# Local attention on stacked 128-row tiles with zero-padded operands, pooled probabilities scaled on ScalarE

### What is the reference?

```python
q_d = q.reshape(B, H, Sd, 4, D).mean(axis=3)          # k_d, v_d alike
out_up = np.repeat(sm_attn(q_d, k_d, v_d), 4, axis=2)
mask = np.abs(pos[:, None] - pos[None, :]) < 4
scores = np.where(mask, scale * np.matmul(q, k.transpose(0, 1, 3, 2)), -1e9)
out_local = np.matmul(softmax(scores), v)
attn = out_up + out_local
x = _moe_ref(attn, moe_phi, moe_w1, moe_w2)           # 32 slots, soft dispatch and combine
out = _moe2_ref(x, moe2_w_gate, moe2_w1, moe2_w2)     # dense: 8 experts, Sinkhorn weights
```

### Which lines change?

Local scores: q stays as two heads on 128 partitions and is the stationary operand; k is held twice, once with head 0 in rows 0-63 and zeros below, once with head 1 in rows 64-127 and zeros above, so that one matmul of 128 rows gives a block's scores for both heads. Local values: two quads are stacked in one 128-row operand; the windows of v lie at slots by the parity of the quad with the other rows zero, the turned probabilities in two halves with the other rows zero, and one matmul gives two quads of one head. A pair then has 24 matmuls for scores and 24 for values, in place of 48 and 48. The split of each into a first and a second part goes. The zeros are written once at the start. The multiplication of the pooled probabilities moves from GpSimd to ScalarE, as four copies with a scale for each partition. The transfers of q, k and the windows of v are cut into parts, the buffers are two deep (three and four before), the turning of the local probabilities is two instructions, and VectorE and ScalarE take the local part of a round ahead of the pooled one.

```diff
-NQK, NVW, NVR, NQP, NVP, NSM, NPT, WARM = 3, 4, 2, 2, 3, 3, 2, 2
+NQK, NVW, NVR, NQP, NVP, NSM, NPL, NPT, WARM = 2, 2, 2, 2, 3, 3, 2, 2, 2
...
-    qk = sb(first, "qk", [P, NQK, 2 * KAT])
+    qk = sb(first, "qk", [P, NQK, 3, KAT])
...
-    vwin = sb(attn, "vwin", [P, NVW, NB, P])
+    vwin = sb(attn, "vwin", [P, NVW, 2, NB, P])
...
-    pl = sb(attn, "pl", [P, NSM, 2 * NB, BK])
+    pl = sb(attn, "pl", [P, NPL, 2 * NB, BK])
...
-    plT = sb(attn, "plT", [P, NPT, 2 * NB, BK])
+    plT = sb(attn, "plT", [P, NPT, 2 * NB, 2, BK])
...
-            e.dma_start(qk[:, n, :], qk_d[i, :, :]).then_inc(qk_in[n].sem, 16)
...
+            e.dma_start(qk[:, n, 0, 0:S], q_d[i, :, :]).then_inc(qk_in[n].sem, 16)
+            for hd in range(2):
+                rr = slice(DH * hd, DH * (hd + 1))
+                e.dma_start(qk[rr, n, 1 + hd, EDGE:EDGE + S], k_d[i, rr, :]).then_inc(qk_in[n].sem, 16)
...
+        def load_vwin(i):
+            m = i % NVW
             if i >= NVW:
                 on.wait_ge(pv_done, i - NVW)
-            e.dma_start(vwin[:, m, :, :], vwin_d[i, :, :, :]).then_inc(vwin_in[m].sem, 16)
+            for j in range(QUADS):
+                kk = slice(BK * j, BK * (j + 1))
+                e.dma_start(vwin[kk, m, j % 2, :, :], vwin_d[i, kk, :, :]).then_inc(vwin_in[m].sem, 16)
...
-            on.wait_ge(qk_in[n], i)
...
-            e.tensor_tensor(qk_half[:, :, :, :], tokens[:, :, :, 0:2], tokens[:, :, :, 2:4],
-                            ALU.add).then_inc(qk_halved.sem, 1)
-            on.wait_ge(qk_halved, i)
+            halves = [(qk[:, n, 0, 0:S], slice(0, P), 0)]
+            halves += [(qk[DH * hd:DH * (hd + 1), n, 1 + hd, EDGE:EDGE + S], slice(DH * hd, DH * (hd + 1)), 1)
+                       for hd in range(2)]
+            for a, (src, rr, which) in enumerate(halves):
+                src = src.rearrange("p (g j) -> p g j", j=POOL)
+                e.tensor_tensor(qk_half[rr, which, :, :], src[:, :, 0:2], src[:, :, 2:4],
+                                ALU.add).then_inc(qk_halved.sem, 1)
+                on.wait_ge(qk_halved, (i, a))
...
-        def normalise_pooled(i):
-            n = i % NSM
-            on.wait_ge(soft, (i, "rec"))
-            e.tensor_tensor(pd[:, n, :, :], pd[:, n, :, :],
-                            pooled_stat[:, n, 2, :].unsqueeze(2).broadcast_to([SPH, 4, SP]),
-                            ALU.mult).then_inc(dprob.sem, 1)
...
-            if r:
-                normalise_pooled(r - 1)
-            if r < PAIRS:
-                pool_v(r)
+            pool_v(r)
...
+        def normalise_pooled(i):
+            n = i % NSM
+            on.wait_ge(soft, (i, "rec"))
+            for m in range(4):
+                got = e.activation(pd[:, n, m, :], pd[:, n, m, :], ACT.Copy,
+                                   scale=pooled_stat[:, n, 2, m:m + 1])
+            got.then_inc(dprob.sem, 1)
...
+        on.wait_ge(ones_set, "ones")
+        for half in range(2):
+            hh = slice(DH * half, DH * (half + 1))
+            e.activation(plT[hh, :, :, 1 - half, :],
+                         ones[hh, 0:BK].unsqueeze(1).unsqueeze(1).broadcast_to([DH, NPT, 2 * NB, BK]), ACT.Copy,
+                         scale=0.0).then_inc(v_zero.sem, 1)
+        for j in range(QUADS):
+            kk = slice(BK * j, BK * (j + 1))
+            e.activation(vwin[kk, :, 1 - j % 2, :, :].rearrange("p n b d -> p n (b d)"),
+                         ones[kk, 0:1].unsqueeze(2).broadcast_to([BK, NVW, NB * P]), ACT.Copy,
+                         scale=0.0).then_inc(v_zero.sem, 1)
...
-                exps_pooled(r)
+                exp_local(r)
             job((r, 1))
...
-                exp_local(r)
+                exps_pooled(r)
...
+            if 0 < r <= PAIRS:
+                normalise_pooled(r - 1)
...
-            e.transpose(plT[:, i % NPT, :, :].rearrange("p b k -> p (b k)"),
-                        pl[:, n, :, :].rearrange("p b k -> p (b k)")).then_inc(soft.sem, 1)
+            on.wait_ge(v_zero, 1)
+            for half in range(2):
+                hh = slice(DH * half, DH * (half + 1))
+                e.transpose(plT[hh, i % NPT, :, half, :], pl[hh, i % NPL, :, :]).then_inc(soft.sem, 1)
...
+        e.memset(qk[:, :, 0, S:KAT], 0.0).then_inc(qk_zero.sem, 1)
+        for hd in range(2):
+            rr = slice(DH * hd, DH * (hd + 1))
+            e.memset(qk[rr, :, 2 - hd, :], 0.0).then_inc(qk_zero.sem, 1)
+            for cols in (slice(0, EDGE), slice(EDGE + S, KAT)):
+                e.memset(qk[rr, :, 1 + hd, cols], 0.0).then_inc(qk_zero.sem, 1)
...
-                max_pooled(r)
+                less_local(r)
...
-                less_local(r)
+                max_pooled(r)
...
-                     mask_b[:, :].unsqueeze(1).broadcast_to([P, 2, NB * BK]), start=True, stop=False)
-            local_scores(at, 0).then_inc(scored_first.sem, 1)
+            local = bank[LOCAL][:, 0:2 * NB * BK]
+            e.matmul(local, ident_b[:, :], mask_b[:, :].unsqueeze(1).broadcast_to([P, 2, NB * BK]),
+                     start=True, stop=False)
+            for g in range(NB):
+                for j in range(QUADS):
+                    n, cc = SQ * j + BQ * g, slice(BK * j, BK * (j + 1))
+                    got = e.matmul(local.rearrange("p (h b k) -> p h b k", h=2, b=NB)[cc, :, g, :], at[:, 0, n:n + BK],
+                                   at[:, 1:3, n:n + BK], start=False, stop=(g == NB - 1), tile_position=(0, BK * j))
+            got.then_inc(scored.sem, 1)
...
-            on.wait_ge(scored_first, i)
-            local_scores(at, 1).then_inc(scored.sem, 1)
...
-        def local_scores(at, hd):
-            rr = slice(DH * hd, DH * (hd + 1))
-            for g in range(NB):
-                for j in range(QUADS):
-                    n, col = SQ * j + BQ * g, BK * (NB * hd + g)
-                    got = e.matmul(bank[LOCAL][BK * j:BK * (j + 1), col:col + BK], at[rr, n:n + BK],
-                                   at[rr, KAT - EDGE + n:KAT - EDGE + n + BK], start=False,
-                                   stop=(hd == 1 and g == NB - 1), tile_position=(DH * hd, BK * j))
-            return got
...
-            on.wait_ge(vwin_in[i % NVW], i)
-            on.wait_ge(soft, (i, "turned"))
+            on.wait_ge(vwin_in[i % NVW], (i, QUADS - 1))
+            on.wait_ge(v_zero, QUADS + 1)
+            on.wait_ge(soft, (i, "turned1"))
             if i:
                 on.wait_ge(x_made, (i - 1, 1))
-            local_values(i, (0, 1)).then_inc(pv_first.sem, 1)
+            for g in range(NB):
+                for par in range(2):
+                    for hd in range(2):
+                        rr = slice(DH * hd, DH * (hd + 1))
+                        e.matmul(bank[MIXED[par]][rr, 0:2 * SQ].rearrange("p (jj c) -> p jj c", jj=2)[
+                            :, :, BQ * g:BQ * (g + 1)], vwin[:, i % NVW, par, g, rr],
+                            plT[:, i % NPT, NB * hd + g, :, 0:BQ], start=True, stop=True, tile_position=(0, DH * hd))
             on.wait_ge(v_pooled, i)
             on.wait_ge(pdT_copied, (i, 1))
             for kh in range(2):
                 for hd in range(2):
                     rr = slice(DH * hd, DH * (hd + 1))
-                    e.matmul(bank[MIXED[0]][rr, UP_AT:UP_AT + SP], v_pool[:, i % NVP, kh, rr],
-                             pdT[:, hd, kh, :], start=(kh == 0), stop=(kh == 1))
-            on.wait_ge(pv_first, i)
-            local_values(i, (2, 3)).then_inc(pv_done.sem, 1)
...
-        def local_values(i, quads):
-            for g in range(NB):
-                for j in quads:
-                    for hd in range(2):
-                        kk, rr = slice(BK * j, BK * (j + 1)), slice(DH * hd, DH * (hd + 1))
-                        col = SQ * (j // 2) + BQ * g
-                        got = e.matmul(bank[MIXED[j % 2]][rr, col:col + BQ], vwin[kk, i % NVW, g, rr],
-                                       plT[kk, i % NPT, NB * hd + g, 0:BQ], start=True, stop=True,
-                                       tile_position=(BK * j, DH * hd))
-            return got
+                    got = e.matmul(bank[MIXED[0]][rr, UP_AT:UP_AT + SP], v_pool[:, i % NVP, kh, rr],
+                                   pdT[:, hd, kh, :], start=(kh == 0), stop=(kh == 1))
+            got.then_inc(pv_done.sem, 1)
...
-    qk = np.zeros((PAIRS, P, 2 * KAT), np.float32)
-    qk[:, :, 0:S], qk[:, :, KAT:KAT + S] = heads_t(q), heads_t(k)
...
-    arrays = {"qk": qk, "vwin": vwin, "vpool": vpool,
+    arrays = {"q": heads_t(q), "k": heads_t(k), "vwin": vwin, "vpool": vpool,
```

More of the change, by code:

```diff
@@ L130, in dense_plan, with program @@
     return plan
-def program(nc, qk_d, vwin_d, vpool_d, wts_d, phi_d, gate_d, ident_d, sel_d, mask_d, out_d):
+def program(nc, q_d, k_d, vwin_d, vpool_d, wts_d, phi_d, gate_d, ident_d, sel_d, mask_d, out_d):
     F32, F32R, BF16 = mybir.dt.float32, mybir.dt.float32r, mybir.dt.bfloat16
@@ L161, in program @@
     prob = sb(whole, "prob", [P, TT + 1, E + 1])
```

(84 more changed lines are left out.)

### Where does the old version spend its time?

How to read it: one execution, slowest core, us unless ns; L and a number is a source line. 1 busy time by engine, 2 the same in 40 slices (tenths; PEclk the granted TensorE clock), 3 DMA queues, 4 the chain that set the end, 5 groups by cost and what they waited for, 6 DMA issues and landing times.

```text
span 1175.7 us, 18610 instructions
## 1 busy us (share of the span) xinstructions
PE 1145.0 (97%) x8155; PEld 900.3 (77%) x8155; DVE 476.5 (41%) x827; ACT 330.9 (28%) x675; POOL 216.1 (18%) x143
## 2 busy tenths in 40 slices
PE   7999998888999999999999999999999999999998
PEld 4767776346788888888888888888888888888887
DVE  5444542428433533353335334433533353335331
ACT  3332332124132322232223223222323142214120
POOL 6535430213011203021101112011201120302000
PEclk8555555997999999999999999999999999999999
DMA  9764524763001100110101010101100110000111
GB/s 300 269 214 162 195 88 191 308 290 144 1 1 72 72 1 6 66 72 1 73 1 72 1 72 1 72 1 72 71 2 1 72 72 1 1 1 25 39 45 54
DMA packets 13953, 93.91 MB, mean 80 GB/s; under 512 B 1840, under 2 KB 2224, under 8 KB 9776
## 3 DMA queue, kind: packets, MB, share of 16 engines
q1 hardware_dynamic: 12864, 78.04, 18.1%
q10 hardware_dynamic: 1008, 14.68, 3.2%
HBM read 88.00 MB, written 4.72 MB: 79 GB/s over the span
## 4 chain that ended last, share of the span: by engine, by line
PE 96%; DVE 2%; ACT 1%; issue 1%; DMA 0%; SPq 0%; DVEq 0%; ACTq 0%
PE banks L1265 23%; PE banks L1267 23%; PE banks L1266 22%; PE banks L1241 6%; PE banks L1055 4%; PE banks L1013 2%; PE banks L1071 2%; PE banks L1044 1%; PE banks L1001 1%; PE banks L1024 1%; PE banks L1148 1%; PE banks L1170 1%; PE banks L1231 1%; PE banks L1232 1%; PE banks L1101 1%
## 5 line engine op out<-in xcount | busy, mean ns | idle before, releaser
L1265 PE MATMUL banks<-w_hi,h_hi 128*128 128x512 f32 x1152 | 455.3, 395 | 1.4 <-DVE acc L936 1.4
L1267 PE MATMUL banks<-w_hi,h_lo 128*128 128x512 f32 x1152 | 452.0, 392 | 0.0
L1266 PE MATMUL banks<-w_lo,h_hi 128*128 128x512 f32 x1152 | 449.4, 390 | 0.0
L920 DVE SCALAR_TENSOR_TENSOR h_lo<-banks,h_hi 128x512 fp32r<-128x512 f32 (+1 forms) x320 | 203.8, 638 | 486.8 <-ACT h_hi L665 486.8
L665 ACT ACTIVATE h_hi<-banks 128x512 fp32r<-128x512 f32 (+1 forms) x320 | 177.9, 556 | 590.3 <-PE banks L1241 590.3
L1267 PEld LDWEIGHTS banks<-w_hi,h_lo 128*128 128x128 f32 x1152 | 216.4, 188 | 51.8
L1265 PEld LDWEIGHTS banks<-w_hi,h_hi 128*128 128x128 f32 x1152 | 216.7, 188 | 48.1 <-DVE acc L936 1.9
L1266 PEld LDWEIGHTS banks<-w_lo,h_hi 128*128 128x128 f32 x1152 | 216.7, 188 | 47.7
L503 POOL TENSOR_TENSOR w_lo<-ring,w_hi 128x2048 fp32r<-128x2048 f32 x15 | 69.1, 4610 | 446.4 <-ACT w_hi L640 446.4
L1241 PE MATMUL banks<-cT,tst 128*128 128x512 f32 (+1 forms) x320 | 120.1, 377 | 1.8 <-DVE h_lo L920 1.7
L510 POOL TENSOR_TENSOR w_lo<-ring,w_hi 128x512 fp32r<-128x512 f32 x36 | 54.6, 1541 | 259.8 <-ACT w_hi L656 259.4
(11 more groups left out here) (140 smaller groups left out, 701.6 us busy)
## 6 DMA issues: line engine op xcount, KB each, us to landing
ring<-in_wts SPq DMA_DIRECT2D x25, 2048.0 KB, 8.0
ring<-in_wts ACTq DMA_DIRECT2D x7, 2048.0 KB, 10.4
qk<-in_qk SPq DMA_DIRECT2D x16, 587.0 KB, 5.0
vwin<-in_vwin SPq DMA_DIRECT2D x16, 384.0 KB, 6.1
vraw<-in_vpool SPq DMA_DIRECT2D x16, 288.0 KB
out<-acc SPq DMA_DIRECT2D x18, 256.0 KB, 2.0
mask<-in_mask SPq DMA_DIRECT2D x1, 96.0 KB, 3.5
ident<-in_ident SPq DMA_DIRECT2D x1, 64.0 KB, 3.3
```

Of the source, the lines that this page charges most:

```text
L920: e.scalar_tensor_tensor(out=h_lo[:, g % 2, f, 0:w], in0=z_bank(g, f)[:, 0:w], scalar=0.0, in1=h_hi[:, g % 2, f, 0:w], op0=ALU.max, op1=AL ...
L1265: e.matmul(b[:, :], h_hi[:, g % 2, f, tile], w2_hi[:, f, :], start=(f == 0), stop=False)
L1266: e.matmul(b[:, :], h_hi[:, g % 2, f, tile], w2_lo[:, f, :], start=False, stop=False)
L1267: got = e.matmul(b[:, :], h_lo[:, g % 2, f, tile], w2_hi[:, f, :], start=False, stop=(f == FT - 1))
```

### How fast was the old version?

| | before |
|---|---|
| median of 3 runs, us | 1176.6 (1169.6 to 1182.44) |
| profiled execution, time, us | 1177.53 |
| profiled execution, span, us | 1175.7 |
| mean granted TensorE clock | 0.914 |
| PE busy | 1145.0 us (97%), 8155 matmul records |
| PEld busy | 900.3 us (77%) |
| DVE / ACT / POOL busy | 476.5 / 330.9 / 216.1 us |
| DMA | 93.91 MB, mean 80 GB/s |

### What was expected?

TensorE's own work was taken to limit the attention stage. Some 28 us less, 5 from the matmuls and 23 from the clock, gave 1149 us, range 1116 to 1174.

### What happened to the run time?

Change in run time: -1.5%.

The kernel after takes 1162.78 us (median of 4, 1155.51 to 1168.06), the kernel before 1178.46 us (median of 4): a ratio of 0.9849, 95% interval 0.9808 to 0.9889, or 15.7 us less. The profiled execution, at 1155.51 us, is the quickest of the four, so differences read from its trace are a little larger: its span is 1153.7 us against 1175.7 us.

The account below looks back on a forecast made before the run.

Parts of the forecast that it names:

- The matmuls themselves: Attention scores and values: halving the matmuls saves little at the low clock, 0.3 us a pair, 5 us in all.
- The weight loads: Values of a pair: two column groups share load time, 57 ns x 48, or 2.75 us, against 2.84 us.
- the strongest way to slower: Values: column groups do not share loads, 5.5 us a pair, adding 40 us: about 1216 us; slower by over 1%: 0.10.
- The clock term: Attention stage: stacked tiles raise TensorE's clock for about a third of 165 us, saving near 42%, 23 us.
- What holds the round below that: Attention rounds: below TensorE's gain, copies and softmax hold the round; what DMA or GpSimd gain counts little.
- The scaling on ScalarE: Attention stage: ScalarE takes over 1.5 us of GpSimd work a pair, in four pieces of about 0.37 us, with room.

### Why was the prediction right, and where its terms were off?

The change made the kernel 15.7 us faster (1178.46 to 1162.78 us, ratio 0.9849, interval 0.9808 to 0.9889), where 1149 us and a range of 1116 to 1174 had been forecast. The main cause is the one named, the stacked 128-row tiles and the clock that came with them: TensorE was granted a mean clock of 0.82 between 40 and 160 us, against 0.51 before. With the small tiles alone put back, on the new operands and buffers, the clock was 0.51 again and the time 1185.19 us, so with small tiles the rest of the change costs some 6 us and gains nothing.

That the time fell inside the range is in part luck. Some 28 us had been forecast, 5 from the matmuls and 23 from the clock. Stacking could give twice that, 56.1 us, but transfers took 33.7 us of it, and the rest of the change cost the 6 us, which the forecast had put at nothing. Two errors of opposite sign left about 16.

- **The matmuls themselves** were said to save little at the low clock, 0.3 us a pair. Measured: 1.60 to 1.44 us for scores and 2.84 to 2.60 us for values, 0.40 us a pair. This held.
- **The weight loads** of the two column groups were said to share their time (2.75 us a pair for the values), the strongest way to slower being that they do not (5.5 us). The values took 2.60 us, or 54 ns a record, against the 114 ns estimated for loads one after the other, so that way to slower did not come. The Trainium skill, "TensorEngine Tiling (Array Packing)", section "Key Properties", says that different tiles can load weights and multiply in parallel; the 54 ns agree with it.
- **The clock term** was put at 23 us, for a third of the stage at the higher level. From 20 to 175 us the mean was 0.77, by a mix of 0.50 and 1.00 an estimated 54% of the time at the higher level. So the gain on offer was larger than forecast: with q, k and the windows of v loaded only for the first two pairs, and used again by the later ones, stacking was worth 56.1 us (1181.88 us with the small tiles, 1125.77 us with the stacked ones).
- **What holds the round below that** is the step that failed. The prediction said copies and softmax, and that DMA counts little because TensorE's own work is the limit. With the small tiles this is true: leaving out the reload gained 3.3 us, hardly clear of the spread. With the clock up, the limit moves to the transfers: leaving out the reload gained 37 us, TensorE's waits of 10.9 us for the windows of v and 6.0 us for the third pair vanished, and only then did waits for VectorE and ScalarE lead the list (the largest 7.2 us in sum). So of the 56.1 us that stacking can give, 33.7 us went back to the transfers, and 22.4 us were left.
- **A wait cost its own time and the clock behind it,** which the prediction did not count. In the kernel after TensorE waited 5.0 us for windows of v at 43 us; the clock was 1.00 before that wait and 0.50 after it, and the values that followed took 2.60 us in place of 1.43. Beside the trace without the reload, TensorE stood idle for 19.4 us more over the stage and was busy for 6.1 us longer on as many rounds.
- **The scaling on ScalarE** was counted only as work for which ScalarE has room, and what it takes off GpSimd as counting little. With it back on GpSimd the kernel took 1171.29 us, about 0.7% more, so about half of the 15.7 us hangs on this move. By the traces, GpSimd pools v, the raw v waits for that at the head of SyncE's queue, and the windows of v stand behind it: TensorE's waits for them went from 10.9 to 22.3 us. Again the statement was taken from a profile in which TensorE was the limit.

The halved count of matmuls is needed too. With each stacked matmul cut in two, the clock stayed at 0.80 but the values cost 2.82 us a pair at the high clock in place of 1.43, no less than the small tiles at the low clock (2.84), and the time was 1183.14 us. At the low clock, on the other hand, the halved count saves only the 0.40 us a pair. The gain comes from both together.

Not settled by these runs is which of the two stacked groups, scores or values, brings the clock up, and how the 37 us divide between q and k on one side and the windows of v on the other. Nor did a run tell apart why the transfers come late: the buffers two deep, the smaller parts, the order in the queue, or the DMA engines themselves, whose busy share from 40 to 160 us went from 0.58 to 0.86.

### What carries over to other kernels?

Where TensorE is busy all of the time at 0.50 of its clock, small tiles may cost more than their own time: put a change of tile shape to the test by the granted clock of that stage, and not by the sum of its matmuls alone. Before counting what a faster engine is worth, ask what will hold the round next: here reloads that cost 3 us at the low clock cost 37 us at the high one, and the change had cut the buffers to two deep. An engine off the path may still count if a queue of transfers waits for it.

### What did the runs show of the hardware?

TensorE's matmuls were recorded busy for 118.29 of 120 us, with small tiles and no reload, and the clock granted was 0.50; with stacked tiles and idle times of 28.9 us in the same stretch it was 0.82. With 128 rows and as many matmuls as before it was 0.80. In this stage the recorded busy time and the granted clock went opposite ways.

It is not the idle time that brought the clock up. In the kernel after the clock went down with each of the longer waits (of 6.0, 5.0, 5.1, 3.6, 2.8 and 2.0 us, each ending between 20 and 175 us) and came back while TensorE was at work again, on stacked tiles among the rest. The first three lines below are 4 us before, in and after one of these waits (length, busy time of PE, PEld, DVE, ACT and POOL, clock, DMA share, GB/s); the last is the kernel before, in which the clock had fallen after a wait of 3.2 us at 22 us and, with small tiles and hardly a wait, came back only for a few us.

```profile
40.00:44.00 4.00, 3.32 (x75) 2.33 (x71) 3.24 (x8) 2.23 (x9) 0.83 (x2) 1.00 0.96 348
44.00:48.00 4.00, 0.00 (x0) 0.00 (x0) 2.02 (x5) 2.85 (x13) 0.00 (x0) 0.73 0.92 259
48.00:52.00 4.00, 3.66 (x56) 3.33 (x56) 0.00 (x0) 0.00 (x0) 0.00 (x0) 0.50 1.07 220
```

```profile
28.00:190.00 162.00, 158.38 (x3167) 119.02 (x3169) 75.02 (x174) 55.15 (x201) 66.14 (x62) 0.51 0.50 170
```

At 19 us, before that fall, a value group of the same small tiles took 0.82 us, so these can run at the high clock; what they hardly did is bring it back. Why the clock is granted in one form and not in the other, no run here shows.

Loading 64 columns of weights on 128 rows and multiplying 48 columns took 54 ns a record at the low clock and 30 ns at the high one (2.60 and 1.43 us for 48), with two column groups in turn. Halving the moved columns, at twice the count, left it at 29 ns at the high clock (2.82 us for 96).
